# Queries and keys of an attention stage brought in already turned, the weight load of the scores reading at a stride of 8

**Profiler page.** One profiled execution on the slowest core, in us unless ns is written; L12 is line 12 of the kernel. 1 busy time (PEld: TensorE's weight loads), 2 busy tenths in 40 slices (PEclk: granted clock), 3 DMA queues, 4 the chain that ended last, 5 costly groups with the idle time before them and its releaser, 6 DMA issues.

```text
span 764.7 us, 15993 instructions
## 1 busy us (share of the span) xinstructions
PE 689.3 (90%) x5442; PEld 483.9 (63%) x5442; DVE 363.2 (47%) x1531; ACT 218.6 (29%) x701; POOL 207.4 (27%) x288
## 2 busy tenths in 40 slices
PE   3789899897799999973499999999999999999995
PEld 3679788796599998962464555555555455454552
DVE  4577778878322222237757365473653636400000
ACT  3679788883111122210010211111111111111210
POOL 7376657732223322330102102021020210320001
PEclk8899999999899999985699999999999999999998
DMA  9999999688492539710427024070250712570000
GB/s 225 203 230 221 237 237 214 160 215 289 140 393 97 189 106 404 277 16 2 160 106 278 27 111 181 14 277 28 92 198 15 265 41 72 221 277 14 28 14 28
DMA packets 130279, 120.41 MB, mean 157 GB/s; under 512 B 95660, under 2 KB 95668, under 8 KB 130032
## 3 DMA queue, kind: packets, MB, share of 16 engines
q1 hardware_dynamic: 115312, 87.90, 38.0%
q10 hardware_dynamic: 9360, 15.47, 6.6%
q0 software_dynamic: 5552, 16.31, 6.1%
HBM read 105.52 MB, written 15.80 MB: 159 GB/s over the span
## 4 chain that ended last, share of the span: by engine, by line
PE 73%; DMA 8%; DVE 7%; POOL 4%; issue 4%; SPq 3%; POOLq 0%; ACTq 0%; ACT 0%; DVEq 0%
PE bank L1252 22%; PE bank L1267 22%; PE bank L1111 5%; PE bank L1096 5%; PE bank L946 3%; PE bank L1181 3%; PE bank L968 2%; PE bank L956 2%; DMA rows<-mix,idx_out 2%; DMA mix<-rows,idx_in 2%; POOL scratch L708 1%; DMA scratch<-in_q 1%; PE bank L1214 1%; DMA weights<-in_v 1%; PE bank L980 1%
## 5 line engine op out<-in xcount | busy, mean ns | idle before, releaser
L1267 PE MATMUL bank<-weights,scratch 128*128 128x512 f32 x384 | 175.2, 600 | 0.0
L1252 PE MATMUL bank<-scratch,weights 128*128 128x384 f32 x512 | 174.5, 494 | 0.2 <-issue 0.2
L1252 PEld LDWEIGHTS bank<-scratch,weights 128*128 128x128 f32 x512 | 93.4, 190 | 61.4 <-issue 7.6
L1267 PEld LDWEIGHTS bank<-weights,scratch 128*128 128x128 f32 x384 | 69.6, 190 | 70.7 <-issue 68.4
L1343 ACT ACTIVATE scratch<-shared,neg_max 128x120 f32<-128x120 f32 x192 | 73.5, 387 | 23.1 <-DVE neg_max L1505 19.3
L1456 ACT ACTIVATE scratch<-bank 128x384 f32<-128x384 f32 x64 | 31.4, 490 | 150.4 <-PE bank L1252 150.4
L708 POOL TENSOR_TENSOR scratch<-scratch,row_inv 128x480 f32<-128x480 f32 x48 | 47.3, 986 | 66.7 <-DVE row_inv L1515 66.3
L883 POOL DMA_INDIRECT out<-scratch,idx x24 | 24.8, 1033 | 148.3 <-ACT scratch L1462 146.5
L1462 ACT COPY scratch<-bank 128x512 f32<-128x512 f32 x24 | 14.1, 586 | 151.2 <-PE bank L1267 151.2
L946 PE MATMUL bank<-scratch 128*128 128x120 f32 x384 | 53.4, 286 | 0.0
L1505 DVE CUSTOM_DVE_ANT_0 shared<-bank,scratch 128x120 f32<-128x120 f32 x192 | 42.6, 278 | 21.7 <-PE bank L946 19.6
(11 more groups left out here) (259 smaller groups left out, 960.4 us busy)
## 6 DMA issues: line engine op xcount, KB each, us to landing
weights<-in_moe_w SPq DMA_DIRECT2D x20, 2048.0 KB, 7.9
scratch<-in_moe_w SPq DMA_DIRECT2D x8, 2048.0 KB, 12.5
weights<-in_moe_w ACTq DMA_DIRECT2D x16, 512.0 KB, 5.7
mix<-in_v SPq DMA_DIRECT2D x40, 192.0 KB
rows<-row SPq DMA_DIRECT2D x24, 272.0 KB, 4.5
scratch<-in_q SPq DMA_DIRECT2D x24, 256.0 KB, 5.1
weights<-in_k SPq DMA_DIRECT2D x21, 256.0 KB, 5.7
weights<-in_v ACTq DMA_DIRECT2D x24, 192.0 KB, 4.4
```

The lines of the kernel that those rows point to most:

```text
L1252: last = mm(hb2[f % 2][:, 0:CAP], w1_sb[odd][:, c, f * P:(f + 1) * P], xT2[odd][:, c, :], start=(c == 0), stop=(c == C - 1), skip_group_ch ...
L1267: last = mm(yb2[c % 2][:, :], hT2[odd][:, f, c * P:(c + 1) * P], w2_sb[odd][:, f, :], start=(f == 0), stop=(f == FC - 1), skip_group_check ...
```

**Starting point.**

- median of three: 765.97 us
- the profiled execution: 766.38 us, span 764.7 us, mean granted clock 0.956
- PE busy: 689.3 us (90%), 5442 instructions
- DVE / ACT / POOL busy: 363.2 / 218.6 / 207.4 us
- score products L946: 384 instructions, 53.4 us busy, mean 286 ns of one
- turning keys L922, queries L933: 96 each, 16.0 and 16.1 us busy
- DMA packets: 130279, of them under 512 B 95660; 120.41 MB

**Reference program.**

```python
B, H, S, D = 4, 8, 768, 64
block, window = 32, 16
k_sum = k.reshape(B, H, S // block, block, D).max(axis=3)
v_sum = v.reshape(B, H, S // block, block, D).mean(axis=3)
scores_l = scale * q @ k.T                     # kept where |i - j| < window
scores_s = scale * q @ k_sum.T + log(block)
a = softmax(concat([masked scores_l, scores_s]))
attn = a @ concat([v, v_sum])
x = attn.transpose(0, 2, 1, 3).reshape(B * S, H * D)   # 3072 x 512
x = moe(x)       # skip score, 8 experts, 512 -> 1024 -> 512
out = moe2(x)    # 8 experts of equal capacity
```

**Patch.** The program that calls the kernel (in `kernel()`, ahead of the launch) lays the inputs out: keys as padded windows with room for the maxima, queries turned with the half tiles and head pairs innermost, value rows padded, the three gate matrices as one. The kernel loads keys straight into `kwin` (four transfers a batch) and the queries into `qbd` in two transfers a tile of 64 partitions each, whose zeros are written once per buffer (four buffers now). The weights of a score product are read from `qbd` with a step of 8 float32 elements. The transposes of queries and keys, their copies and the edge copies go; both groups of the first block means, and the maxima of the first batch, are made by VectorE.

```diff
-        qbd = [part(HP, 2, P) for _ in range(2)]
-        q_nat = [part(DM) for _ in range(3)]
+        qbd = [part(2, QH, HP, 2) for _ in range(QR)]
...
-            def load_k(b, j):
-                src = k_rows[b, j * P:(j + 1) * P]
-                sp.dma_start(k_nat[b % 2][:, j, :].rearrange("p (h d) -> p h d", h=H), src
-                             ).then_inc(s.k_tile[b % 2 * TB + j], 16)
+            def load_k(b, h):
+                sp.dma_start(kwin[b % 2][:, h, :, :].rearrange("p n w -> p (n w)"), k_windows[b, :, h, :]
+                             ).then_inc(s.k_in[b % 2 * HP + h], 16)
             def load_queries(t):
-                b, w = t // TB, t % TB
-                sp.dma_start(q_nat[t % 3].rearrange("p (h d) -> p h d", h=H), q_rows[b, w * P:(w + 1) * P]
-                             ).then_inc(q_in[t % 3], 16)
+                for x in range(2):
+                    sp.dma_start(qbd[t % QR][x * QH:(x + 1) * QH, x, :, :, :].rearrange("p n h a -> p (n h a)"),
+                                 q_turned[t, x * QH:(x + 1) * QH, :]).then_inc(q_in[t % QR], 16)
             def load_window(g):
                 b, n = g // NH, g % NH
-                lo = max(0, QH * n - WINDOW)
-                hi = min(S, QH * n + QH + WINDOW)
-                p0 = lo - (QH * n - WINDOW)
-                sp.dma_start(vwin[g % VR][p0:p0 + hi - lo, :].rearrange("p (h d) -> p h d", h=H), v_rows[b, lo:hi]
-                             ).then_inc(v_in[g % VR], 16)
+                sp.dma_start(vwin[g % VR][0:WK, :], v_rows[b, QH * n:QH * n + WK, :]).then_inc(v_in[g % VR], 16)
...
-            for j in range(0, TB, 2):
-                load_k(0, j)
+            load_k(0, 0)
+            load_k(0, 1)
             load_queries(0)
-            load_queries(1)
-            sp.wait_ge(s.zeroed, 1)
+            load_k(0, 2)
+            load_k(0, 3)
             load_window(0)
             load_window(1)
-            load_queries(2)
-            load_k(1, 0)
+            load_queries(1)
             load_window(2)
-            sp.wait_ge(s.q_turned, 1)
-            load_queries(3)
             keep_means(0)
             sp.wait_ge(s.v_sum_out, 64)
             for g in range(3):
                 load_means(g)
-            load_k(1, 1)
+            load_queries(2)
             for g in range(3, VR):
                 load_window(g)
                 load_means(g)
-                load_k(1, g - 1)
-            load_k(1, TB - 1)
-            sp.dma_start(gate_weights[:, :, 0:E], moe2_w_gate.rearrange("(c p) e -> p c e", p=P)).then_inc(s.gates_in, 16)
-            with nc.allow_non_contiguous_dma(reason="one column of 512 weights"):
-                sp.dma_start(gate_weights[:, :, E:E + 1],
-                             moe_w_skip.rearrange("(c p o) -> p c o", p=P, o=1)).then_inc(s.gates_in, 16)
-            sp.dma_start(gate_weights[:, :, E + 1:], moe_w_gate.rearrange("(c p) e -> p c e", p=P)).then_inc(s.gates_in, 16)
+            load_queries(3)
+            sp.dma_start(gate_weights[:, :, :].rearrange("p c e -> p (c e)"), gates_packed).then_inc(s.gates_in, 16)
+            for h in range(HP):
+                load_k(1, h)
...
-                if t + 4 < NT:
-                    sp.wait_ge(s.q_turned, t + 2)
-                    load_queries(t + 4)
-                if b + 2 < B:
-                    for j in ((), (), (0,), (1,), (2, 3), (4, 5))[w] if b == 0 else (w,):
-                        sp.wait_ge(s.k_turned, TB * b + j + 1)
-                        load_k(b + 2, j)
+                if t + QR < NT:
+                    sp.wait_ge(s.scored, 2 * t + 2)
+                    load_queries(t + QR)
+                if b >= 1 and b + 1 < B and w < 2:
+                    sp.wait_ge(s.scored, NH * b)
+                    load_k(b + 1, 2 * w)
+                    load_k(b + 1, 2 * w + 1)
...
-            left_edges(0)
-            right_edges(0)
-            maxima(0)
-            pool.wait_ge(s.blocks_in2, 16)
-            fold(0, 0, slice(1, 2))
+            for h in range(HP):
+                pool.wait_ge(s.kmax, h + 1)
+                nc.gpsimd.tensor_copy(kwin[0][:, h, :, WK:W],
+                                      kmaxT[0][:, h, :].rearrange("p (o n) -> p o n", o=1).to_broadcast([P, NH, NB])
+                                      ).then_inc(s.windows_made, 1)
...
-            def turn_k(kk, to):
-
-                b, j = kk // TB, kk % TB
-                pe.wait_ge(s.k_tile[b % 2 * TB + j], 16 * (b // 2 + 1))
-                for h in range(HP):
-                    last = nc.tensor.transpose(to[:, h * P:(h + 1) * P], k_nat[b % 2][:, j, h * P:(h + 1) * P], ident[:, :])
-                last.then_inc(s.k_turned, 1)
-
-            def turn_queries(t):
-
-                pe.wait_ge(q_in[t % 3], 16 * (t // 3 + 1))
-                if t:
-                    pe.wait_ge(s.qT_made, t)
-                if t >= 4:
-                    pe.wait_ge(s.row_made, t - 3)
-                for h in range(HP):
-                    last = nc.tensor.transpose(qx[:, h * P:(h + 1) * P], q_nat[t % 3][:, h * P:(h + 1) * P], ident[:, :])
-                last.then_inc(s.q_turned, 1)
-
             def score(g):
                 b, n = g // NH, g % NH
                 if n == 0:
-                    pe.wait_ge(s.windows_made, b + 1)
+                    pe.wait_ge(s.windows_made, HP + b)
+                if g < 2 * QR:
+                    pe.wait_ge(s.q_zeroed, g // 2 + 1)
                 if g % 2 == 0:
-                    pe.wait_ge(s.qT_made, g // 2 + 1)
+                    t = g // 2
+                    pe.wait_ge(q_in[t % QR], 32 * (t // QR + 1))
                 if g >= 2:
                     pe.wait_ge(s.masked_made, HP * (g - 1))
                 for h in range(HP):
-                    last = mm(sc[g % 2][:, h * W:(h + 1) * W], qbd[g // 2 % 2][:, h, g % 2, :], kwin[b % 2][:, h, n, :],
+                    last = mm(sc[g % 2][:, h * W:(h + 1) * W], qbd[g // 2 % QR][:, :, :, h, g % 2].rearrange("p x n -> p (x n)"), kwin[b % 2][:, h, n, :],
                               start=True, stop=True)
...
+            for i in range(QR):
+                v_.memset(qbd[i][0:QH, 1, :, :, :], 0.0)
+                v_.memset(qbd[i][QH:P, 0, :, :, :], 0.0).then_inc(s.q_zeroed, 1)
...
+            def first_mean(group):
+                dve.wait_ge((s.blocks_in0, s.blocks_in2)[group], 16)
+                for step in range(5):
+                    half = BLOCK * D >> step + 1
+                    v_.tensor_tensor(out=x0[0:HB, group, 0:half], in0=x0[0:HB, group, 0:half],
+                                     in1=x0[0:HB, group, half:2 * half], op=ALU.add).then_inc(s.first_chain, 1)
+                    dve.wait_ge(s.first_chain, 5 * group + step + 1)
+                v_.tensor_scalar(v_mean[0][0:HB, group, :], x0[0:HB, group, 0:D], 1.0 / BLOCK, None, ALU.mult
+                                 ).then_inc(s.v_mean_made, 1)
+            first_mean(0)
+            block_max(0, 0)
+            first_mean(1)
+            for h in range(1, HP):
+                block_max(0, h)
...
+def lay_out(q, k, v, moe_w_skip, moe_w_gate, moe2_w_gate, **rest):
+    import numpy as np
+    batch, heads, seq, dim = q.shape
+    half = 64
+    q_turned = q.reshape(batch, heads // 2, 2, seq // (2 * half), 2, half, dim).transpose(0, 3, 2, 6, 5, 1, 4)
+    padded = np.pad(k, ((0, 0), (0, 0), (WINDOW, WINDOW), (0, 0)))
+    keys = np.stack([padded[:, :, n * half:n * half + half + 2 * WINDOW] for n in range(seq // half)], axis=2)
+    keys = np.pad(keys, ((0, 0), (0, 0), (0, 0), (0, seq // BLOCK), (0, 0)))
+    n, w = keys.shape[2:4]
+    k_windows = keys.reshape(batch, heads // 2, 2, n, w, dim).transpose(0, 2, 5, 1, 3, 4)
+    v_rows = np.pad(v.transpose(0, 2, 1, 3), ((0, 0), (WINDOW, WINDOW), (0, 0), (0, 0)))
+    gates = np.concatenate([moe2_w_gate, moe_w_skip[:, None], moe_w_gate], axis=1)
+    wide = gates.shape[1]
+    return dict(rest, v=v,
+                q_turned=q_turned.reshape(batch * seq // (2 * half), 2 * dim, heads * half),
+                k_windows=k_windows.reshape(batch, 2 * dim, heads // 2, n * w),
+                v_rows=v_rows.reshape(batch, seq + 2 * WINDOW, heads * dim),
+                gates_packed=gates.reshape(-1, 2 * dim, wide).transpose(1, 0, 2).reshape(2 * dim, -1))
```

More of the change, by code:

```diff
@@ L44, in __init__ @@
     def __init__(self, sem):
-        self.k_tile = [sem(f"k_tile{i}") for i in range(12)]
+        self.k_in = [sem(f"k_in{i}") for i in range(8)]
         self.first_chain = sem("first_chain")
-        self.k_turned = sem("k_turned")
-        self.kT_vector = sem("kT_vector")
-        self.kT_scalar = sem("kT_scalar")
         self.kmax = sem("kmax")
@@ L62, in __init__ @@
         self.zeroed = sem("zeroed")
+        self.q_zeroed = sem("q_zeroed")
         self.place_cleared = sem("place_cleared")
@@ L67, in __init__ @@
         self.q_in2 = sem("q_in2")
+        self.q_in3 = sem("q_in3")
         self.v_in0 = sem("v_in0")
@@ L73, in __init__ @@
```

(142 more changed lines are left out.)

**After the run.** The edit cost 2.3% of the run time.

The changed kernel takes 785.15 us (median of 4 runs, 783.65 to 785.79) against 766.56 us for the kernel before (4 runs, 765.37 to 768.05): the ratio is 1.0229 with a 95% interval of 1.0194 to 1.0263, 18.6 us slower. The forecast was 748 us, 738 to 762, faster.

What follows compares the result with a forecast made beforehand. The prediction took TensorE to bound attention, the first 187 of 766 us. Its sum was 766 - 17.6 (transposes) - 3 (start) + 2.6 = 748 us, range 738 to 762.

Steps and rivals of the forecast that it cites:

- TensorE bounds attention, and what comes after only starts sooner or later: Attention, first 187 of 766 us: TensorE busy 18.9 of every 20 us sets the time; everything after is untouched.
- The load at a step of 32 bytes takes at most 0.14 us: Score products in attention: strided weight load, sticking out 0.03 us over 384 at most, 12 us; 0 to 3 us taken.
- bound of 0.07 us: Score products: upper limit for loading 128 weight columns, from sixteen loads of 64 columns in 0.55 us.
- the rival at three times the load: Scores in attention: load of 0.21 us sets the pace, 38 us more against 21 less, 783 us; slower had 0.12.
- The sum's + 2.6 us: Last term of the forecast sum, added to the time after the savings of 17.6 and 3 us.
- the 21 us of all transposes: Attention: TensorE time of all 192 query and key transposes taken out, 0.11 us each.
- 160 transposes of 0.11 us: Attention on TensorE: transposes not ahead of the first scores, whose removal takes 17.6 us off the bound engine.
- 2 or 3 us for VectorE: Attention: VectorE comes close to being the bound at 2.9 us a half tile and may keep this much.
- The start gains 3 us: Start of attention: few large descriptors and blocks asked for first, against twice the key bytes and both means on VectorE.
- both means on VectorE: Start of attention: VectorE does both means first, named as counting against the gain there, without a size.

**Why the prediction was wrong.**

The main cause of the measured 785.15 us is the weight load at a step of 8 float32 elements (32 bytes). One such load follows the other every 0.25 us, where a product without the step followed the other every 0.11 us, so the load sets the pace of TensorE, the bound engine of attention, at every score product. One change of the layout shows it: with the same turned queries lying side by side the kernel took 768.61 us instead of 785.15, and the eight score instructions of a half tile took 0.89 us instead of 1.90 to 2.00. The kernel before, with its queries written and read at the step of 8 and nothing else changed, went from 766.19 to 797.41 us, with groups of 1.90 us.

1. *TensorE bounds attention, and what comes after only starts sooner or later.* Right. The changed kernel's TensorE is busy 20.00 us of the 20 from 65 to 85 us, and attention's last transposes start at 202.09 us where they started at 182.67, 19.4 us later; what follows them took 582.0 us before and 581.5 us after. (In the other kernels it took 581.8 to 585.8 us.)

2. *The load at a step of 32 bytes takes at most 0.14 us and stays hidden under the 0.11 us of a product, for 0 to 3 us in all.* This is the step that failed. A group of eight score loads of the changed kernel, from the timeline of all engines:

```profile
98.58 1.99 PEld L869 LDWEIGHTS bank<-scratch 128*128 128x128 f32 x8
98.58 2.17 PE L869 MATMUL bank<-scratch 128*128 128x120 f32 x8
```

   That is 1.99 / 8 = 0.25 us a load, against the bound of 0.07 us that had been taken for a load without a step. A pair of half tiles went from 5.19 us (side by side) to 7.11 us, 46 us over 24 pairs. The prediction had doubled a bound read from a load at step 1 and called it the likely case; nothing in the rows said how a stepped load behaves, and the rival at three times the load, 783 us, was the one that came true, with a chance of only 0.12. The sum's + 2.6 us stood for this load and for VectorE together; the load alone cost 46. That 783 us lies so near 785.15 is in part luck: the load took 0.25 us and not 0.21, which makes 46 us and not 38, and what came back was not the 21 us of all transposes but 17.6 us of transposes and 8.8 us of waits that the slow loads filled, less a later start.

   The Trainium skill (SBUF — State Buffer, section Door 1: The DMA port swizzle, the note on SBUF cachelines) says that accesses keep full speed while at least two fall into one 16-byte line. The runs agree with that sentence: groups of 0.89 and 0.93 us at distances of 4 and 8 bytes, 1.86 and 1.90 us at 16 and 32. The same note gives 4 float32 as how far one can stride for free. Read as a step of 4 elements, the measured 1.86 us contradicts that, and the measurement decides.

3. *160 transposes of 0.11 us come off the bound engine, 17.6 us.* Their size was right (0.43 us less a pair where queries alone were turned: 5.62 us before, in the two lines below, and 5.19 with the queries side by side). That all of it would reach the end was not. With the step taken away attention ended at 181.26 us against 182.67, only 1.4 us earlier, and the kernel still took 768.61 us against 766.19. TensorE's waits in attention, which were 15.3 us before (7.7 for scaled probabilities, and 2.0, 1.9, 1.4, 1.2 and 1.1 for the rest), became 25.2 us (16.2, 6.2 and 2.8). The other engines' chain of mask, exponential, sum, scaling and the arrival of data was closer to being the limit than the busy times of 14 to 17 us in 20 said. The waits alone cost 9.9 us more, 8.5 of them for scaled probabilities, where the prediction set aside 2 or 3 us for VectorE. The longest of those waits, 2.90 us, began with a key window of the next batch that landed late, with VectorE waiting for it ahead of the masks. With the later start of 2.7 us the sum is - 17.6 + 2.7 + 9.9 = - 5.0 us, against the measured - 1.4; the remaining 3.6 us were not separated, and stretches at half the clock (0.50 from 99 to 104 us, behind the 2.90 us wait) are among them.

```profile
163.03 1.05 PE L946 MATMUL bank<-scratch 128*128 128x120 f32 x8
...
168.65 1.05 PE L946 MATMUL bank<-scratch 128*128 128x120 f32 x8
```

4. *The start gains 3 us.* Wrong. The first scores start at 20.90 us where they started at 18.24. The chain that ends in them is this, from the critical path of the changed kernel:

```profile
1.68 12.84 DMA weights<-in_v
14.54 1.23 DVE weights L1485
...
17.54 0.19 DVE mix L1488
17.73 2.59 DVE scratch L1352 x3
20.38 0.44 POOL scratch L660
20.90 4.05 PE bank L869 x16
```

   The second group of value blocks lands at 14.5 us, VectorE makes its mean (14.54 to 17.73), then three of the four maxima, and GpSimd copies them. The prediction had named both means on VectorE and put no time on them; the key windows, twice the bytes, are not in this chain, though whether their traffic held up the value blocks (in the old kernel's chain a group of them landed at 13.2 us) was not tried. A query tile then came 3.6 us late, with the clock lowered behind it. With the second batch's keys asked for behind those queries the kernel took 786.18 us at the step of 8 and 767.64 us at the step of 1, no gain clear of the noise.

Together the rows of the changed kernel give + 46 (loads) - 17.6 (transposes) + 2.7 (first score) - 8.8 (waits of 15.3 that became 3.6 + 2.9) = 22.3 us, where 19.4 was measured. Of the difference of 2.9 us, 1.7 are the first three half tiles: the old kernel did their 24 score instructions at half the clock (0.50 from 18 to 22 us) in 4.78 us, the changed one in 5.95 us, so they cost 1.2 us more and not 2.9. The rest was not traced.

What turning the inputs elsewhere is worth thus depends on the bound. With a step of 8 on both sides it is 797.41 - 785.15 = 12.3 us; with a step of 1 on both it is 766.19 - 768.61, a loss of 2.4 us (0.06 to 0.72%), and none at all with the second batch's keys asked for later (ratio 0.9995, 0.9958 to 1.0032). How much of it is the larger traffic of the key windows was not isolated.

**What to carry to other kernels.**

Lay float32 weights so that at least two of those read one after the other share 16 bytes: a step of 2 cost 0.04 us in a group of eight score instructions, a step of 4 or 8 about doubled the group. Before giving an operand of the bound engine a new access pattern, look for a row that has that pattern; where there is none, give the slow case a large chance, and weigh it with its multiplicity, here 384. And when work comes off the busiest engine, compare the length of the others' chain with the new pace, not their busy shares with 100%.

**What the runs showed of the hardware that was not expected.**

- The jump lies between distances of 8 and 16 bytes, and from 16 to 32 bytes almost nothing is added (groups of 0.89, 0.93, 1.86, 1.90 us).
- Writing at the step of 8 costs ScalarE as well: the copies of queries from PSUM (64 partitions x 512 float32) took 1092 ns in the median with the step and 580 ns without, in the kernel before with and without it:

```profile
L1332 ACT COPY scratch<-bank x48: 1078/1092/1114, 10.8 to 196.2; 64x512 f32<-64x512 f32 x48
```

- A short gap of TensorE can be followed by a lowered clock and so cost more than itself. After the wait of 3.56 us that ended at 48.45 us, the changed kernel was granted half the clock, 1.2 of 2.4 GHz, until about 58 us, and four transposes took 1.11 us instead of 0.60:

```profile
46.00:48.00 2.00, 0.00 (x0) 0.00 (x0) 0.00 (x0) 0.06 (x1) 0.27 (x1) 1.00 1.07 223
48.00:50.00 2.00, 1.55 (x6) 1.55 (x7) 0.00 (x0) 0.00 (x0) 2.00 (x2) 0.61 1.05 276
50.00:52.00 2.00, 1.39 (x7) 1.11 (x6) 1.25 (x9) 0.84 (x5) 1.92 (x3) 0.50 0.91 272
...
56.00:58.00 2.00, 2.00 (x20) 1.66 (x21) 1.83 (x12) 1.10 (x6) 1.22 (x3) 0.50 0.61 188
58.00:60.00 2.00, 2.00 (x17) 1.88 (x13) 2.00 (x3) 1.36 (x6) 0.76 (x1) 0.83 0.20 63
```

  In these slices the granted clock is the third number from the right. The products at the step of 8 were hardly longer there (2.27 us against 2.16 for a group), while with the queries side by side a group at half the clock took 1.70 us from start to start (102.40 to 104.10 us) instead of 0.89. Why the stepped loads did not follow the clock was not tried.
